# Routing counts from a running scan, tile tables on ScalarE and VectorE, stores spread over more pairs, finer waits

## The chip, the cores and the metric

The kernel runs on one core of a Trainium2 chip. The metric is the device time of one execution in microseconds (us); the median of the kernel before is 890.19 us over three runs.

## The reference, cut to what matters

Three stages run one after the other: causal attention with a decay, a mixture of experts in which each token goes to its best expert, and a feed-forward layer with a maximum over three products.

```python
# attention: 4 batches x 8 heads, 576 tokens, head size 64
scores = q @ k.T / 8 + decay; scores[causal] = -1e9
x = softmax(scores) @ v                      # -> x: 2304 tokens x 512
# experts: 8, hidden width 1024
logits = normed(x) @ normed(expert_emb).T / tau
e = argmax(logits, axis=1)
y = gate[e] * (relu(x @ w1[e]) @ w2[e])
# output layer, hidden width 768
h = max(y @ u1, y @ u2, y @ u3); out = h @ w_out
```

## The kernel before

The five engines run programs written out by hand, and every wait is a semaphore. Each stage is a function that returns one program per engine; an engine runs `attention`, then `routing`, then `experts`, then `output`.

**Attention** goes over 16 pairs of heads. In each pair TensorE runs nine steps of scores, transposes and value products. SyncE loads the operands of the pairs to come: `qk_raw` (queries and keys), `v_sb`, `vT_sb`, and the two rows of decay sums per head that become the last rows of `kl` (from `cum_dram`, 4.5 KB). From pair 8 on, `later_work(n)` of SyncE's program, with n = pair - 8, puts further transfers between those: parts of the attention result `xall` go to `x_dram`, and the first expert's weights come in `raw`. For pair n + 8 the sequence is: qk of the second head, then `later_work(n)`, then v of the second head, then the next pair's `kl` rows. One store of three whole blocks is 768 KB, one of three half blocks 384 KB, one piece of weights 512 KB.

**Routing** starts when the last value product is done. Tokens lie as 18 blocks of 128 (`NC` = 18, one token per partition); `onehot` marks each token's expert. VectorE must find for each token its place in a list sorted by expert, in which each expert starts on a whole tile of 128 places (`NT` = 25 tiles). TensorE counts: `before` (ones above the diagonal) times `onehot` gives the number of tokens of that expert ahead within the block, `ones` times `onehot` the number in each block. VectorE copies the counts, scans them over blocks, rounds up to tiles by going through int32 and a shift, and gets `pos`; it splits `pos` by another shift into a tile and a row. The list is then turned round by a product of two 0/1 tables on TensorE: `row_hot` (18 x 128, VectorE) and `tile_token` (`tile_hot` times the two parts of the token number, GpSimd). The result `token_at` says which token stands where. GpSimd gathers the first tile's rows by it, TensorE transposes them (`m_psX`), ScalarE copies them to `m_x_high`, and the experts' products begin. ScalarE meanwhile squares the second nine blocks of `xall` (for the norms), converts four pieces of weights, and takes a square root and an exponential, each after a table load.

**Experts** works through 25 tiles: up product, ReLU, transposes, down product in `psY`; ScalarE's `y_copy` copies `psY` to `y` and issues its store. At the last tile this copy and this store stand in ScalarE's program ahead of `x_high`, the first copy of the output stage.

**Output** takes groups of three tiles: `step` makes `psU` for six pieces f and the maximum of three products as `h_high` and `h_low`; `down` multiplies them with the output weights in `psD`. `down` of the last group is the end of the kernel; it begins with a wait on all six pieces of `h_low`.

Of the kernel before, what the change touches and what calls it, by code (L numbers as in the profile page):

```python
# [23 lines left out]
I32 = mybir.dt.int32  # L24
# [7 lines left out]
P = 128  # L32
# [3 lines left out]
BIG = 3.0e38  # L36

# [13 lines left out]
def build(nc, qk, v, vT, f, emb, tau, w1, w2, wf, out):  # L51
# [26 lines left out]
    with ExitStack() as top:  # L78
# [34 lines left out]
        with ExitStack() as early:  # L113
# [8 lines left out]
            d.onehot = shared("onehot", [P, d.NC, d.E], BF16)  # L122
# [5 lines left out]
            d.token_no = shared("token_no", [P, d.NC, 2], BF16)  # L128
# [64 lines left out]
def attention(nc, d, sem):  # L193
# [45 lines left out]
    with ExitStack() as ctx:  # L239
# [90 lines left out]
        def sync(sp):  # L330
# [32 lines left out]
            def later_work(n):  # L363

                if n < 3:
                    sp.wait_ge(x_done, NP)
                    store_blocks(sp, 3 * n, 3 * n + 3, 0, DM)
                if n == 4:
                    sp.wait_ge(x_done, NP + 2 * n)
                    for m in range(3):  # L370
                        store_blocks(sp, BS + 3 * m, BS + 3 * m + 3, 0, DM // 2)
                if n == 6:
                    sp.wait_ge(x_done, NP + 2 * n)
                    store_blocks(sp, BS, 2 * BS, DM // 2, DM * 3 // 4)
                if 1 <= n <= d.QW:
                    load_expert(sp, d, 0, 0, n - 1)
# [37 lines left out]
        def gpsimd(pool):  # L414
# [71 lines left out]
            for out, pattern, step in ((d.tile_no[:, :, :], [[1, d.NT], [0, E]], 0), (d.row_no[:, :], [[1, P]], 0),  # L486
                                       (d.all_tiles[:, :], [[1, d.NT]], 0),
                                       (d.token_no[:, :, 0], [[1, d.NC]], 0),
                                       (d.token_no[:, :, 1], [[0, d.NC]], 1)):
                nc.gpsimd.iota(out, pattern, base=0, channel_multiplier=step,  # L490
                               allow_small_or_imprecise_dtypes=True).then_inc(const_ready, 1)
            pool.wait_ge(const_ready, 6)
            nc.gpsimd.affine_select(out=d.before[:, :], in_=d.ones[:, :], compare_op=ALU.is_gt, fill=0.0, base=0,
                                    pattern=[[1, P]], channel_multiplier=-1).then_inc(const_ready, 1)
            pool.wait_ge(const_ready, 7)
# [10 lines left out]
        def vector(dve):  # L506
# [195 lines left out]
            finish_x(NP - 1)  # L702

        def scalar(act):
# [27 lines left out]
            def square(n, count):  # L732

                act.wait_ge(squared, count)
                nc.scalar.activation(junk[:, :].unsqueeze(1), d.xall[:, ds(n, 1), :], ACT.Square,
                                     accum_out=d.ssq[:, ds(n, 1)]).then_inc(squared, 1)
# [38 lines left out]
            act.wait_ge(x_done, NH)  # L775
            for n in range(BS, 2 * BS):
                square(n, n + 1)
# [147 lines left out]

def sum_logits(nc, d, first, last, heads):
# [5 lines left out]
def first_greatest(nc, d, dve, low, high, chain):  # L932
# [14 lines left out]
    nc.vector.tensor_tensor(d.onehot[:, low:high, :], rank, row(first), ALU.is_equal).then_inc(d.onehot_ready, 1)  # L947
# [21 lines left out]
def routing(nc, d, sem):  # L969
    NC, E, NT = d.NC, d.E, d.NT  # L970
    logits, top, rank, onehot = d.logits, d.top, d.rank, d.onehot
    ones, before, tile_no, row_no, all_tiles, token_no = d.ones, d.before, d.tile_no, d.row_no, d.all_tiles, d.token_no
    QC = NC // 3
    norm_done, shifted, exps_done = sem("norms_done"), sem("shifted"), sem("route_exps_done")
    chain, counts_done = sem("r_chain"), sem("counts_done")
    pos_ready, gate_ready, tables_ready = d.pos_ready, d.gate_ready, d.tables_ready
    split_ready, row_hot_ready = sem("pos_split_ready"), sem("row_hot_ready")
    tile_hot_ready, tile_token_ready = sem("tile_hot_ready"), sem("tile_token_ready")
    inverse_done, token_at_ready = sem("inverse_done"), sem("token_at_ready")
    with ExitStack() as ctx:  # L980
# [9 lines left out]
        zeros = sb("r_zeros", [P, NC * E])  # L990
        count = sb("count", [P, E, NC])
        upto = sb("upto", [P, E, NC])
        place = sb("place", [P, E, NC])
        total = sb("total", [P, E])
        total_i = sb("total_i", [P, E], I32)
        ntiles = sb("ntiles", [P, E])
        tiles = sb("tiles", [P, E])
# [5 lines left out]
        tile_i = sb("tile_i", [P, NC], I32)  # L1003
        tile_of = sb("tile_of", [P, NC])
        tile_of_b = sb("tile_of_b", [P, NC], BF16)
        row_of = sb("row_of", [P, NC], BF16)
# [5 lines left out]
        token_parts = sb("token_parts", [P, 2, NT])  # L1012
        psC = ps("r_psC", [P, 512])
        psB = ps("r_psB", [P, 512])
        psI = ps("r_psI", [P, 512])

        def by_expert(x):
            return x.rearrange("p n e -> p e n")
# [10 lines left out]
        def gpsimd(pool):  # L1029

            pool.wait_ge(d.const_ready, 7)
            pool.wait_ge(tile_hot_ready, 1)
            for i in range(2):
                nc.gpsimd.tensor_tensor(tile_token[:, :, i, :], tile_hot[:, :, :], row(token_no[:, :, i], NT),
                                        ALU.mult).then_inc(tile_token_ready, 1)
# [7 lines left out]
        def vector(dve):  # L1043
            links = [0]

            def link(ins):
# [5 lines left out]
            dve.wait_ge(d.const_ready, 7)  # L1052
            nc.vector.tensor_tensor(shift[:, :, :], logits[:, :, :], row(top[:, :], E), ALU.subtract)
            link(nc.vector.memset(zeros[:, :], 0.0))

            dve.wait_ge(counts_done, 1)
            link(nc.vector.tensor_copy(count[:, :, :], by_expert(psC[0:P, 0:NC * E].rearrange(
                "p (n e) -> p n e", e=E))))
            link(nc.vector.tensor_tensor_scan(upto[:, :, :].rearrange("p e n -> p (e n)"),
                                              count[:, :, :].rearrange("p e n -> p (e n)"), zeros[:, :], 0.0,  # L1060
                                              ALU.add, ALU.add))
            link(nc.vector.tensor_tensor(place[:, :, :], upto[:, :, :], count[:, :, :], ALU.subtract))
            link(nc.vector.tensor_tensor(total[:, :], upto[:, :, NC - 1], place[:, :, 0], ALU.subtract))

# [691 lines left out]
```

## Time and profile before

| | us |
|---|---|
| three runs | 890.87, 886.77, 890.19 |
| median | 890.19 |
| profiled execution: time | 892.33 |
| profiled execution: span of the trace | 890.5 |
| TensorE busy | 846.0 |

The profiled execution is one run under the profiler; its time is 1.8 us more than its span and 2.1 us more than the median. All positions below are us from the start of its span.

### The profile page before, as it was taken

To read this page: it belongs to the slowest core of one execution; us is meant where nothing else is said; L and a number is where in the kernel's file an instruction comes from. 1 tells how busy PE (TensorE), PEld (TensorE's weight loads), DVE (VectorE), ACT (ScalarE), POOL (GpSimd) and SP (SyncE) were. 2 spreads that over 40 slices of the span, in tenths; PEclk is the share of its full clock that TensorE was granted. 3 is DMA by queue.
4 is the path that set the end of the run, shared out by engine and by line. 5 is a ranking of instruction groups with operands and counts; after the bars stand their busy time and mean duration, and the time that the engine had idled before them with its cause. 6 is when DMAs were issued, how large, how long until landed. Compare 5 with 4: busy or idle time off the path is not lost.

```text
span 890.5 us, 16588 instructions
## 1 busy us (share of the span) xinstructions
PE 846.0 (95%) x4964; PEld 770.3 (87%) x4965; DVE 423.0 (48%) x929; ACT 351.6 (39%) x678; POOL 263.9 (30%) x269
## 2 busy tenths in 40 slices
PE   4999999998659999999999999899999999999997
PEld 3999999998548888888888888699999999999995
DVE  5777777776895826538874000145131312213120
ACT  4666667675654433344343443233211212122111
POOL 3433333543235545545655433301010100000000
PEclk9999999998859999999999999899999999999999
DMA  6656557882555636346665110423010100000001
GB/s 163 207 127 152 128 129 202 229 216 70 158 180 174 198 108 213 108 151 202 195 204 187 37 47 24 121 82 107 35 37 35 36 16 21 1 36 1 36 1 36
DMA packets 53126, 98.16 MB, mean 110 GB/s; under 512 B 23704, under 2 KB 27160, under 8 KB 53088
## 3 DMA queue, kind: packets, MB, share of 16 engines
q1 hardware_dynamic: 46048, 79.83, 30.8%
q0 software_dynamic: 3440, 11.27, 4.3%
q10 hardware_dynamic: 3600, 6.56, 2.0%
q8 instruction: 23, 0.38, 0.2%
q14 instruction: 15, 0.12, 0.0%
HBM read 79.67 MB, written 17.97 MB: 110 GB/s over the span
## 4 chain that ended last, share of the span: by engine, by line
PE 94%; DVE 2%; DMA 2%; ACT 1%; issue 1%; SPq 0%; ACTq 0%; DVEq 0%
PE m_psH L1404 16%; PE m_psY L1404 16%; PE o_psU L1652 9%; PE o_psU L1653 9%; PE o_psU L1654 9%; PE psO L868 7%; PE psT L846 5%; PE psS L823 3%; PE o_psD L1652 3%; PE o_psD L1653 3%; PE o_psD L1654 3%; PE psO L863 2%; PE psS L824 2%; PE m_psT L1431 2%; PE psT L878 2%; PE m_psX L1394 1%
## 5 line engine op out<-in xcount | busy, mean ns | idle before, releaser
L1404 PE MATMUL m_psH<-wexp,m_x_high 128*128 x400 | 103.9, 403 | 1.0 <-ACT m_x_high L1341 1.0
L720 ACT ACTIVATE prob<-negs,rowmin 128x128 f32<-128x128 f32 (+2 forms) x144 | 83.4, 580 | 39.7 <-DVE rowmin L548 22.3
L1404 PE MATMUL m_psY<-wexp,m_h_high 128*128 x400 | 97.9, 397 | 1.2 <-ACT m_h_high L1352 1.2
L1652 PE MATMUL o_psU<-x_high,wb_high 128*128 128x384 f32 x288 | 97.6, 339 | 0.0
L952 DVE TENSOR_TENSOR wexp<-raw,wexp 128x1024 fp32r<-128x1024 f32 x60 | 96.3, 1610 | 1.9
L1654 PE MATMUL o_psU<-x_high,wb_low 128*128 128x384 f32 x288 | 96.3, 334 | 0.0
L1653 PE MATMUL o_psU<-x_low,wb_high 128*128 128x384 f32 x288 | 96.2, 334 | 0.0
L1300 POOL TENSOR_TENSOR m_h_low<-hT,m_h_high 128x512 fp32r<-128x512 f32 x48 | 74.7, 1577 | 72.1 <-ACT hT L1353 72.1
L1404 PEld LDWEIGHTS m_psH<-wexp,m_x_high 128*128 128x128 f32 x400 | 74.6, 192 | 16.7 <-issue 1.6
L1404 PEld LDWEIGHTS m_psY<-wexp,m_h_high 128*128 128x128 f32 x400 | 73.4, 188 | 16.1 <-issue 1.4
L1243 DVE CAST wexp<-raw 128x1024 fp32r<-128x1024 f32 x56 | 51.6, 921 | 71.5 <-PE m_psY L1404 71.4
L868 PE MATMUL psO<-v_sb,pT 128*128 128x73 f32 x576 | 75.3, 267 | 0.0
L868 PEld LDWEIGHTS psO<-v_sb,pT 128*128 128x128 f32 x576 | 71.8, 192 | 0.7
L1593 ACT ACTIVATE h_high<-max_so_far 128x384 fp32r<-128x384 f32 x36 | 18.9, 525 | 133.0 <-DVE max_so_far L1622 133.0
L430 POOL TENSOR_TENSOR kl<-qk_raw,kh 64x576 fp32r<-64x576 f32 x32 | 46.7, 1459 | 80.1 <-DVE qs L529 69.0
L846 PE MATMUL psT<-ident,prob 128*128 128x128 f32 x384 | 67.3, 278 | 0.4 <-issue 0.4
L823 PE MATMUL psS<-kh,qs 128*128 128x256 f32 (+2 forms) x128 | 53.8, 421 | 13.9 <-DMA kl<-cum_dram 13.9
L548 DVE CUSTOM_DVE_ANT_0 negs<-psS,later 128x128 f32<-128x128 f32 (+3 forms) x128 | 59.7, 486 | 6.3 <-PE psS L824 2.1
L1360 ACT ACTIVATE y<-m_psY 128x512 f32 (+1 forms) x25 | 15.0, 599 | 112.7 <-PE m_psY L1404 112.7
L1625 DVE TENSOR_TENSOR h_low<-max_so_far,h_high 128x384 fp32r<-128x384 f32 x36 | 20.1, 559 | 82.3 <-ACT h_high L1593 82.3
L1173 POOL DMA_INDIRECT y_gathered<-ys_dram,token_pos x18 | 18.1, 1005 | 135.9 <-PE o_psX L1645 120.7
L1618 DVE TENSOR_TENSOR max_so_far<-o_psU,max_so_far 128x384 f32<-128x384 f32 x36 | 20.0, 556 | 76.7 <-PE o_psU L1654 76.7
(192 smaller groups left out, 1796.0 us busy)
## 6 DMA issues: line engine op xcount, KB each, us to landing
raw<-in_w SPq DMA_DIRECT2D x64, 512.0 KB, 4.9
qk_raw<-in_qk SPq DMA_DIRECT2D x64, 288.0 KB, 4.3
ys_dram<-y ACTq DMA_DIRECT2D x25, 256.0 KB, 2.0
vT_sb<-in_vT SPq DMA_DIRECT2D x16, 288.0 KB, 3.8
raw<-in_wf SPq DMA_DIRECT2D x6, 768.0 KB, 4.5
v_sb<-in_v SPq DMA_DIRECT2D x32, 128.0 KB, 2.5
out_rows_dram<-out_rows SPq DMA_DIRECT2D x16, 256.0 KB, 2.0
x_dram<-xall SPq DMA_DIRECT2D x3, 768.0 KB, 5.6
```

Of the source, the lines that this page charges most:

```text
L548: nc.vector.tensor_tensor_reduce(out=o, in0=a, in1=m, scale=1.0, scalar=BIG, op0=ALU.add, op1=ALU.min, accum_out=rowmin[b][:, :]).then_inc ...
L720: nc.scalar.activation(prob[b][:, 0:keys_of[b]], negs[b][:, :], ACT.Exp, bias=rowmin[b][:, :], scale=-1.0).then_inc(exp_done, 1)
L823: nc.tensor.matmul(o, qs[:, p, q_block[p](u)], kh[:, p, 0:w], start=True, stop=False)
L846: last = nc.tensor.transpose(psT[:, bank, at:at + P], prob[b][:, j * P:(j + 1) * P], d.ident[:, :])
L868: last = nc.tensor.matmul(psO[:, p, at:at + W], pT[b][:, j * P:(j + 1) * P], v_sb[:, p, j, :], start=(j == 0), stop=(j == b))
L952: eng.tensor_tensor(low, d.raw[:, q, :], high.bitcast(F32), ALU.subtract).then_inc(d.pieces_split, 1)
L1243: nc.vector.tensor_copy(high, d.raw[:, q, :]).then_inc(d.pieces_high, 1)
L1300: nc.gpsimd.tensor_tensor(hl[:, half, :], hT[:, half, :], hh[:, half, :].bitcast(F32), ALU.subtract).then_inc(h_lo, 1)
L1404: return nc.tensor.matmul(out, rows[:, c, :], cols, start=start, stop=stop)
L1652: nc.tensor.matmul(out, ah, bh, start=(c == 0), stop=False)
L1653: nc.tensor.matmul(out, ah, bl, start=False, stop=False)
L1654: last = nc.tensor.matmul(out, al, bh, start=False, stop=(c == len(pairs) - 1))
```

## The change

It has four parts.

1. **SyncE's later work.** Of the three half-block stores of n = 4 one moves to n = 5. The weights' pieces, one each at n = 1 to 4, come at n = 1, n = 2 and two at n = 3.
2. **Routing.** VectorE scans `onehot` along the blocks (`seen`), and TensorE multiplies the scan, so the sums over blocks come out of TensorE. Rounding to tiles is done by adding and subtracting a large number (`TO_TILES`), so that no int32 is used. `row_hot` is made block by block, 18 instructions of 128 columns with a per-partition number. One half of `tile_token` is made by VectorE, the other by ScalarE between two squares; GpSimd makes none. The last head's normalisation of `xall` goes from VectorE (`finish_x`) to ScalarE, as six instructions. `shift` is computed later. Four more constants are set by GpSimd in the second pair of heads.
3. **Last expert tile.** The copy of `psY` goes from ScalarE to VectorE, its store from ScalarE's queue to SyncE's.
4. **Last `down`.** In its first of three blocks TensorE waits for each piece of `h_low` apart.

```diff
@@ SyncE, later_work
-                if n == 4:
-                    sp.wait_ge(x_done, NP + 2 * n)
-                    for m in range(3):
+                if n in (4, 5):
+                    sp.wait_ge(x_done, NP + 8)
+                    for m in range(2 * (n - 4), min(2 * (n - 4) + 2, 3)):
                         store_blocks(sp, BS + 3 * m, BS + 3 * m + 3, 0, DM // 2)
-                if 1 <= n <= d.QW:
-                    load_expert(sp, d, 0, 0, n - 1)
+                for q in {1: (0,), 2: (1,), 3: (2, 3)}.get(n, ()):
+                    load_expert(sp, d, 0, 0, q)
@@ ScalarE, attention, after square(BS - 1, BS)
-            act.wait_ge(x_done, NH)
-            for n in range(BS, 2 * BS):
-                square(n, n + 1)
+            act.wait_ge(parts_done, 1)
+            for a in range(2):
+                nc.scalar.activation(d.xall[rows, BS + 2 * FULL, last_head], o[rows, a, 0:D], ACT.Copy,
+                                     scale=rsum[rows, 1, a:a + 1])
+            for n in range(FULL):
+                last = nc.scalar.activation(d.xall[:, BS + FULL + n, last_head], o[:, n + 2, 0:D], ACT.Copy,
+                                            scale=rsum[:, 1, n + 2:n + 3])
+            last.then_inc(x_done, 1)
@@ routing, VectorE
+            nc.vector.tensor_tensor_scan(seen[:, 1:1 + E * NC], hot, hot, 0.0, ALU.add, ALU.max
+                                         ).then_inc(seen_ready, 1)
+            dve.wait_ge(bounds_done, 1)
+            first, total = psE[:, 0:E], psE[:, E:2 * E]
+            link(nc.vector.tensor_scalar(rounded[:, :], total, P / 2 - 0.5, TO_TILES, ALU.add, ALU.add))
...
-                nc.vector.tensor_tensor(row_hot[:, at, :], row(row_of[:, at], P), col(row_no[:, :], QC),
-                                        ALU.is_equal).then_inc(row_hot_ready, 1)
+                for n in range(i * QC, (i + 1) * QC):
+                    last = nc.vector.tensor_scalar(row_hot[:, n, :], row_no[:, :], row_of[:, n:n + 1], None, ALU.is_equal)
+                last.then_inc(row_hot_ready, 1)
+                if i == 0:
+                    dve.wait_ge(tile_hot_ready, 1)
+                    nc.vector.tensor_tensor(tile_token[:, :, 0, :], tile_hot[:, :, :], row(block_no[:, :], NT), ALU.mult
+                                            ).then_inc(block_ready, 1)
@@ routing, ScalarE
+            act.wait_ge(d.x_done, d.NH)
+            for n in range(NC // 2, NC):
+                if n == NC - LATER:
+                    act.wait_ge(tile_hot_ready, 1)
+                    nc.scalar.activation(tile_token[:, :, 1, :], tile_hot[:, :, :], ACT.Copy, scale=d.part_no[:, :]
+                                         ).then_inc(part_ready, 1)
+                square_block(nc, d, act, n, n + 1)
@@ routing, TensorE
-            nc.tensor.matmul(psC[0:P, 0:NC * E], ones[:, :], hot, start=True, stop=True)
-            nc.tensor.matmul(psB[0:P, 0:NC * E], before[:, :], hot, start=True, stop=True
+            nc.tensor.matmul(psR[:, 0:E * NC], before[:, :], onehot[:, :, :].rearrange("p e n -> p (e n)"),
+                             start=True, stop=False)
+            pe.wait_ge(seen_ready, 1)
+            nc.tensor.matmul(psE[:, 0:E], ones[:, :], seen[:, 0:E * NC:NC], start=True, stop=True)
+            nc.tensor.matmul(psE[:, E:2 * E], ones[:, :], seen[:, NC:1 + E * NC:NC], start=True, stop=False)
+            nc.tensor.matmul(psE[:, E:2 * E], d.minus[:, :], seen[:, 0:E * NC:NC], start=False, stop=True
+                             ).then_inc(bounds_done, 1)
+            nc.tensor.matmul(psR[:, 0:E * NC], ones[:, :], seen[:, 0:E * NC], start=False, stop=True
@@ experts, VectorE (last tile) and SyncE
+            dve.wait_ge(down_done, NT + 1)
+            nc.vector.tensor_copy(y[:, (NT - 1) % 2, :], psY[:, :]).then_inc(y_copied, 1)
+            sp.wait_ge(y_copied, NT)
+            sp.dma_start(d.ys_dram[(NT - 1) * P:NT * P, :], y[:, (NT - 1) % 2, :]).then_inc(y_stored, 16)
@@ experts, ScalarE
-            y_copy(NT - 1)
@@ output, TensorE, down
-                count(pe, h_lo, g * K2 + K2)
+                last = isinstance(g, int) and g == NG - 1
+                if not last:
+                    count(pe, h_lo, g * K2 + K2)
...
+                             (lambda f: count(pe, h_lo, g * K2 + f + 1)) if last and i == 0 else None
```

SyncE's order in pair 12 (n = 4) before: the stores and the piece of weights (`raw`) stand between qk of the second head and the v and `kl` loads.

```order
L307 DMA qk_raw<-in_qk 64x1152 x2
L327 DMA x_dram<-xall 128x3x256 x3
L184 DMA raw<-in_w 128x1024
L312 DMA v_sb<-in_v 128x4x64
L314 DMA v_sb<-in_v 64x64
L322 DMA kl<-cum_dram 2x576
```

The same place now, from pair 12 to the third store in pair 13:

```order
L313 DMA qk_raw<-in_qk 64x1152 x2
L333 DMA x_dram<-xall 128x3x256 x2
L318 DMA v_sb<-in_v 128x4x64
L320 DMA v_sb<-in_v 64x64
L328 DMA kl<-cum_dram 2x576
L313 DMA qk_raw<-in_qk 64x1152 x2
L328 DMA kl<-cum_dram 2x576
L318 DMA v_sb<-in_v 128x4x64
L320 DMA v_sb<-in_v 64x64
L313 DMA qk_raw<-in_qk 64x1152 x2
L333 DMA x_dram<-xall 128x3x256
```

No weights come in pair 12 any more and one store less; pair 11 now has `raw` twice where it had it once.

VectorE after the second `onehot`, now; in the kernel before, 27 instructions stand between `onehot` and `row_hot`, of which 21 lie between `r_psC`'s copy and `tile_hot`, that copy counted.

```order
L1064 SCALAR_TENSOR_TENSOR seen<-onehot 128x144
L1069 TENSOR_SCALAR rounded<-r_psE 128x8
L1070 SCALAR_TENSOR_TENSOR tiles_before<-rounded,to_tiles 128x8
L1072 TENSOR_TENSOR base<-tiles_before,r_psE 128x8
L1074 TENSOR_TENSOR place<-r_psR,base 128x144
L1076 TENSOR_TENSOR place<-place,onehot 128x144
L1077 TENSOR_REDUCE pos<-place 128x18
L1078 TENSOR_SCALAR pos_rounded<-pos 128x18
L1079 TENSOR_SCALAR tile_start<-pos_rounded 128x18
L1081 SCALAR_TENSOR_TENSOR row_of<-pos_rounded,pos 128x18
L1084 TENSOR_TENSOR tile_hot<-tile_start,all_tiles 128x450
L1089 TENSOR_SCALAR row_hot<-row_no,row_of 128x128 x6
```

Between the scan and `tile_hot` nine instructions are left; twelve more `row_hot` follow behind VectorE's half of `tile_token`.

ScalarE from the end of attention to the first expert tile, now:

```order
L787 ACTIVATE xall<-psO,rsum 64x64 x2
L790 ACTIVATE xall<-psO,rsum 128x64 x4
L944 ACTIVATE rows,ssq<-xall 128x512 x5
L1136 ACTIVATE tile_token<-tile_hot,part_no 128x18x25
L944 ACTIVATE rows,ssq<-xall 128x512 x4
L1142 ACTIVATE wexp<-raw 128x1024 x4
L1145 ACT_TABLE_LOAD
L1145 ACTIVATE norm<-ssq 128x18
L1147 ACT_TABLE_LOAD
L1147 ACTIVATE expo<-shift 128x144
L1363 ACTIVATE m_x_high<-m_psX 128x512
```

Before, nine squares (`rows,ssq`) ran in one piece, and the `xall` and `tile_token` rows were not on this engine; the rest is the same.

## Rows read from the trace of the kernel before

**Rows 1.** The page: busy time, share of the span, instructions.
```profile
PE 846.0 (95%) x4964; PEld 770.3 (87%) x4965; DVE 423.0 (48%) x929; ACT 351.6 (39%) x678; POOL 263.9 (30%) x269
```

**Rows 2.** Timeline of SyncE's queue: start, duration, what (around pair 12).
```profile
165.05 0.59 SPq L327 DMA_DIRECT2D x_dram<-xall  x1
165.68 0.49 SPq L184 DMA_DIRECT2D raw<-in_w  x1
...
181.10 0.57 SPq L312 DMA_DIRECT2D v_sb<-in_v  x1
...
191.47 1.95 SPq L327 DMA_DIRECT2D x_dram<-xall  x3
193.47 1.45 SPq L184 DMA_DIRECT2D raw<-in_w  x1
...
198.65 0.44 SPq L322 DMA_DIRECT2D kl<-cum_dram  x1
...
212.92 0.58 SPq L312 DMA_DIRECT2D v_sb<-in_v  x1
...
226.12 0.58 SPq L312 DMA_DIRECT2D v_sb<-in_v  x1
```

**Rows 3.** Timeline of TensorE there; in brackets idle before it and its releaser.
```profile
202.36 0.57 PE L823 MATMUL psS<-kh,qs 128*128 128x256 f32 x1 [2.01 <-DMA kl<-cum_dram]
```

**Rows 4.** Windows: length, busy per engine, granted clock, DMA share, GB/s.
```profile
203.00:205.00 2.00, 1.60 (x7) 1.23 (x6) 0.53 (x4) 1.39 (x3) 0.97 (x2) 0.50 0.13 50
...
570.00:576.00 6.00, 2.83 (x17) 2.41 (x16) 1.98 (x3) 2.28 (x4) 4.45 (x5) 0.78 0.61 183
576.00:586.00 10.00, 10.00 (x49) 10.00 (x48) 1.67 (x3) 2.07 (x3) 1.22 (x2) 0.79 0.27 76
...
873.00:878.00 5.00, 5.00 (x16) 3.96 (x15) 0.00 (x0) 0.00 (x0) 0.00 (x0) 0.66 0.00 0
```

**Rows 5.** Timeline of VectorE in routing.
```profile
236.97 0.19 DVE L570 TENSOR_TENSOR logit_parts<-psO,rsum 128x32 f32<-128x32 f32 x1
...
238.52 0.23 DVE L947 TENSOR_TENSOR onehot<-rank,first 128x72 bf16<-128x72 f32 x1
...
240.43 0.46 DVE L1059 TENSOR_TENSOR_SCAN upto<-count,r_zeros 128x144 f32<-128x144 f32 x1
...
245.48 0.63 DVE L1088 TENSOR_TENSOR tile_hot<-tile_of_b,all_tiles 128x450 bf16<-128x450 bf16 x1
...
250.97 0.19 DVE L1097 SCALAR_TENSOR_TENSOR token_at<-token_parts 128x25 uint32<-128x25 f32 x1
```

**Rows 6.** One line of the kernel: minimum, median, maximum ns, first and last start.
```profile
L1093 DVE TENSOR_TENSOR row_hot<-row_of,row_no x3: 952/1691/1697, 246.0 to 248.5; 128x768 bf16<-128x768 bf16 x3
```

**Rows 7.** Timeline of GpSimd in routing.
```profile
246.26 3.13 POOL L1034 TENSOR_TENSOR tile_token<-tile_hot,token_no 128x450 bf16<-128x450 bf16 x2 [14.06 <-DVE tile_hot L1088]
251.46 1.16 POOL L922 DMA_INDIRECT rows<-x_dram,token_at  x1 [2.07 <-DVE token_at L1097]
```

**Rows 8.** Timeline of TensorE in routing.
```profile
238.90 0.28 PE L1144 MATMUL r_psC<-onehot,ones 128*128 128x144 bf16 x1 [2.87 <-DVE onehot L947]
...
255.15 1.09 PE L1394 MATMUL m_psX<-ident,rows 128*128 128x128 f32 x4 [4.46 <-DMA rows<-x_dram,token_at]
```

**Rows 9.** Timeline of ScalarE in routing.
```profile
239.71 0.63 ACT L735 ACTIVATE rows<-xall 128x512 f32<-128x512 f32 x1 [4.40 <-DVE xall L582]
...
246.37 3.88 ACT L1133 ACTIVATE wexp<-raw 128x1024 fp32r<-128x1024 f32 x4
...
253.33 0.32 ACT L1138 ACTIVATE expo<-shift 128x144 f32<-128x144 f32 x1 [0.25 <-DVE shift L1116]
256.27 0.60 ACT L1341 ACTIVATE m_x_high<-m_psX 128x512 fp32r<-128x512 f32 x1 [2.61 <-PE m_psX L1394]
```

**Rows 10.** Timelines of TensorE and ScalarE behind the last expert tile.
```profile
569.89 1.04 PE L1645 MATMUL o_psX<-ident,y_gathered 128*128 128x128 f32 x8
...
570.09 0.60 ACT L1360 ACTIVATE y<-m_psY 128x512 f32<-128x512 f32 x1 [4.66 <-PE m_psY L1404]
...
571.12 1.08 ACT L1570 ACTIVATE x_high<-o_psX 128x512 fp32r<-128x512 f32 x2 [0.44 <-PE o_psX L1645]
```

**Rows 11.** Timeline of TensorE ahead of the last `down`.
```profile
870.02 0.34 PE L1654 MATMUL o_psU<-x_high,wb_low 128*128 128x384 f32 x1
872.23 0.50 PE L1652 MATMUL o_psD<-wo_high,h_high 128*128 128x512 f32 x1 [1.86 <-DVE h_low L1625]
872.56 0.40 PE L1653 MATMUL o_psD<-wo_low,h_high 128*128 128x512 f32 x1
```

More of the change, by code:

```diff
@@ L946, in first_greatest @@
     dve.wait_ge(chain, 4)
-    nc.vector.tensor_tensor(d.onehot[:, low:high, :], rank, row(first), ALU.is_equal).then_inc(d.onehot_ready, 1)
+    nc.vector.tensor_tensor(d.onehot[:, :, low:high].rearrange("p e n -> p n e"), rank, row(first), ALU.is_equal).then_inc(d.onehot_ready, 1)
 def piece_low(eng, d, q, high, low):
@@ L1029, in gpsimd @@
         def gpsimd(pool):
[L1031 to L1035, printed above, removed]
             pool.wait_ge(token_at_ready, 1)
@@ new lines, in vector @@
+            first, total = psE[:, 0:E], psE[:, E:2 * E]
+            link(nc.vector.tensor_scalar(rounded[:, :], total, P / 2 - 0.5, TO_TILES, ALU.add, ALU.add))
+            link(nc.vector.tensor_tensor_scan(tiles[:, 1:1 + E], rounded[:, :], d.to_tiles[:, :], 0.0, ALU.add,
+                                              ALU.subtract))
+            link(nc.vector.tensor_tensor(base[:, :], tiles[:, 0:E], first, ALU.subtract))
+            dve.wait_ge(counts_done, 1)
+            link(nc.vector.tensor_tensor(place[:, :, :], psR[:, 0:E * NC].rearrange("p (e n) -> p e n", n=NC),
+                                         row(base[:, :], NC), ALU.add))
@@ new lines, in vector @@
+            link(nc.vector.tensor_tensor(place[:, :, :], place[:, :, :], onehot[:, :, :], ALU.mult))
+            link(nc.vector.tensor_reduce(pos[:, :], place[:, :, :].rearrange("p e n -> p n e"), AX.X, ALU.add))
+            link(nc.vector.tensor_scalar(pos_rounded[:, :], pos[:, :], P / 2 - 0.5, TO_TILES, ALU.subtract, ALU.add))
+            nc.vector.tensor_scalar(tile_start[:, :], pos_rounded[:, :], TO_TILES, None, ALU.subtract
+                                    ).then_inc(split_ready, 1)
@@ L1099, in vector @@
+            nc.vector.scalar_tensor_tensor(out=d.token_at[:, :], in0=psI[:, 0:NT], scalar=float(P),
+                                           in1=token_low[:, :], op0=ALU.mult, op1=ALU.add
                                            ).then_inc(token_at_ready, 1)
-            nc.vector.tensor_scalar(d.tiles_upto[:, :], tiles[0:1, :], 1.0, None, ALU.add).then_inc(tables_ready, 1)
-            nc.vector.tensor_scalar(d.stores_needed[:, :], tiles[0:1, E - 1:E], 16.0, None, ALU.mult
+            nc.vector.tensor_scalar(d.tiles_upto[:, :], tiles[0:1, 1:1 + E], 1.0 / P, 1.0, ALU.mult,
+                                    ALU.add).then_inc(tables_ready, 1)
@@ L1111, in vector @@
                 nc.vector.tensor_copy(to, of).then_inc(pos_ready, 1)
+            link(nc.vector.tensor_tensor(shift[:, :, :], logits[:, :, :], row(top[:, :], E), ALU.subtract))
             dve.wait_ge(norm_done, 1)
@@ L1647, in turn, with products @@
                 last.then_inc(xT_done, 1)
-            def products(out, pairs):
+            def products(out, pairs, ready=None):
                 for c, (ah, al, bh, bl) in enumerate(pairs):
+                    if ready is not None:
+                        ready(c)
                     nc.tensor.matmul(out, ah, bh, start=(c == 0), stop=False)
```

130 lines of the change are left out of this document (57 added, 73 removed).

## The prediction

> **What bounds the kernel now.** I read the page's busy line first: TensorE is busy 95% of the span and no other engine half of it [rows 1]. So a change can save time only where TensorE is idle or where it runs at its lower clock, and I looked for those places with the list of waits, the windows with the granted clock, and then the timelines of each place. There are four, and the change touches all of them.
>
> Place one is in attention, at 200 us: TensorE stands 2.01 us for the decay rows in `kl` [rows 3], and then its granted clock is 0.50 (1.2 GHz of 2.4) [rows 4]. Place two is routing, from 238.9 to 255.15, in which TensorE does almost nothing and waits on VectorE, GpSimd and a gather [rows 8]. Place three is the change from experts to output at 570 us, where the clock is 0.78 and then 0.79 in the two windows [rows 4]. Place four is the last `down`: 1.86 us of idle for `h_low` [rows 11], and after it a window of 5 us at clock 0.66 [rows 4].
>
> **Part 1, SyncE's later work.** In pair 12 SyncE puts out three stores of 384 KB and 512 KB of weights, 1.66 MB on top of the regular loads; the issues alone take 1.95 and 1.45 us, far above the 0.49 of the same piece of weights in the pair with n = 1 [rows 2]. The `kl` rows go out at 198.65 behind them, and TensorE resumes only at 202.36 [rows 2, 3]. What this costs in all is read from SyncE's clockwork: its v loads wait for a value product of each pair, so they mark pairs. From 212.92 to 226.12 one undisturbed pair is 13.20 us; from 181.10 to 212.92 two pairs take 31.82, which is 31.82 - 26.40 = 5.4 us too long [rows 2]. 2.0 of it is the wait, the other 3.4 is mostly work at clock 0.50.
>
> With the change pair 12 carries 768 KB, pair 13 384 KB, pair 11 1,024 KB. The pair of n = 1 carries 768 KB of stores and 512 KB of weights, 1.28 MB, from 165.05 on, and its issues are not held up [rows 2]; the pairs around it show no wait for `kl` (the one on rows 3 is the only one between 150 and 236). All three new loads are below that one. So I take the whole 5.4 as gone. Bounds: 0 (the stall stays) to 5.4. It is a stall of one profiled execution, and I assume that most timed ones have it.
>
> **Part 2, routing.** The front: `parts_done` comes at 236.97 + 0.19 = 237.2, `onehot` ends at 238.75, both unmoved [rows 5].
>
> VectorE. The scan takes 0.46 as the scan of the same width does [rows 5], to 239.25. TensorE answers about 0.15 after its input (238.90 behind 238.75) and a product takes 0.28 [rows 5, 8]; three narrow ones overlap, so VectorE goes on at about 239.85. Then nine instructions. Before, 20 stood from the scan at 240.43, that one counted, to `tile_hot` at 245.48, 0.253 each [rows 5]: 9 x 0.253 = 2.3. `tile_hot` runs from 242.1 to 242.75, against 245.48 before.
>
> `row_hot`. Before: three instructions of 768 columns, of which the shortest took 0.95 and the median 1.69, while GpSimd made `tile_token` from 246.26 to 249.39 [rows 6, 7]. Now 18 of 128 columns. No row has this form. Upper bound 0.253 each, the price of a chained instruction, 4.6 in all; lower bound nothing. I take 0.15, near 0.95 / 6 = 0.16, because they are not chained: 2.7. VectorE's half of `tile_token` is as wide as `tile_hot`, 0.63 [rows 5]. That ends at 242.65 + 2.7 + 0.63 = 246.0. Before, the last `row_hot` ended at 250.2 and `token_at` at 251.16, 0.96 later [rows 5, 6]. So `token_at` is there at 246.95, 4.2 us earlier; with the bounds, 2.3 to 6.9 earlier.
>
> A rule of the Trainium skill speaks against this step: page "VectorE: DVE Perf Modes", section on the TRN2 errata, says that every SBUF instruction carries a fixed cost and that one should work on 512 elements or more, as small tiles pay it each time. By its formula 18 x (58 + 128)/0.96 ns would be 3.5 us as against 2.6 for three wide ones, but the same page's tier table lets a one-source instruction on bf16 take four elements per cycle, and then it is 18 x 94 ns = 1.7 (both estimates from that page). The shortest wide row, 0.95, agrees with one element per cycle. With 3.5 or 1.7 in place of 2.7 the result below is the same, for the reason in the next paragraph.
>
> ScalarE. The gather is issued 0.30 behind `token_at`, and `m_psX` starts at 255.15, 3.99 behind 251.16 [rows 5, 7, 8]; so `m_psX` would start at 250.95 and end at 252.05. But `m_x_high` stands behind everything else on ScalarE. New there: six normalisations of 64 columns from 237.2, each at most the 0.32 of `expo`, 0 to 1.9 in all [rows 9]; I take 1.4, to 238.6. Squares come every (246.37 - 239.71)/9 = 0.74 [rows 9]; five end at 242.3. Then the wait for `tile_hot`, 242.75 + 0.1, and 0.6 for its half of `tile_token` (a square as wide takes 0.63): 243.45. TensorE gets it before VectorE's half, so it holds up nothing. Four squares end at 246.4, where they ended before. From there the list is unchanged up to `expo`, which can start 0.25 earlier, since it no longer waits for `shift` (VectorE reaches `shift` 4 us earlier) [rows 9]: it ends at 253.4. `m_x_high` starts then, against 256.27: **2.9 us** saved. ScalarE and no longer VectorE ends this stage; bounds 2.3 (`row_hot` at its upper price: `m_psX` ends 253.9) to 3.4 (normalisations free and `tile_hot` earlier).
>
> What is late next: the first products still come at the lower clock, only earlier. The stores of `xall` start with `x_done`, about a microsecond earlier; GpSimd's four constants go on an engine with 30% load [rows 1] and cost nothing there unless TensorE were waiting for `kl` early in attention, which no row shows.
>
> **Part 3, last expert tile.** Eight transposes start at 569.89 and take 1.04, so the first four are done at about 570.4; ScalarE, busy with `y` until 570.69 and with its store's issue, starts `x_high` at 571.12 [rows 10]. Freed of both it starts at 570.5: **0.6** saved. VectorE's copy from 570.1, some 0.7 long as ScalarE's is 0.60 [rows 10], is over before it is wanted for `x_low`, 0.6 behind `x_high`. Were it late, the gain would be 0.3. SyncE's store has nothing behind it that is due.
>
> **Part 4, last down.** The last `psU` product starts at 870.02 and such products follow each other at half their length, 0.17, so the next could start at 870.19. Fifteen of the first block's 18 need only pieces that are long there and take 15 x 0.23 = 3.4 us, longer than the 2.04 to 872.23 [rows 11]. The idle time goes: 2.0. The 5 us at 0.66 behind it [rows 4] are 3.4 us at half clock, in which 1.7 is lost; this fall came only behind the idle time, so I take it as gone too. **3.7** together; bounds 2.0 (clock falls anyway) to 3.7.
>
> **Sum.** 5.4 + 2.9 + 0.6 + 3.7 = 12.6. The profiled time of 892.33 becomes 879.7; the median shown is 2.1 below that execution, and I forecast 890.19 - 12.6 = **877.6 us**.
>
> **Rivals.**
> *The stall in attention stays* (20%). Pair 12 still has 768 KB in 1 KB rows, and pair 11 has 1 MB of weights now ahead of v and `kl`. Against it: n = 1 carries more and is clean [rows 2]. It gives 877.6 + 5.4 = 883.0; half of it, a wait without the fall of the clock, 879.6. It is also the case where timed runs don't have the stall.
> *The clock holds at 570 us too* (8%). The shorter idle time could spare the lower clock there: at 0.78 over 6 us and 0.79 over 10, at most 6 x 0.22 + 10 x 0.21 = 1.3 + 2.1 = 3.4 us is lost, less where TensorE was idle anyway; I take 2.7 [rows 4]. It gives 875. Against it: of the 6.00 - 2.83 = 3.2 us of idle in the first window 2.6 remain.
> *ScalarE or the narrow instructions eat routing's gain* (6%). If each of the 18 took 0.4, or the six normalisations went in series at 0.8, `m_x_high` would be where it was: 880.5.
> *Slower* (2%). The bursts of transfers are only moved: if the double load in pair 11 and the stores in pairs 12 and 13 each made a stall as the old one, three times 5.4 = 16.2 stands against the 12.6, and the kernel is at 893.8. The point from which it decides is the third stall; two give 888.4.
> *The sum as it stands*: 64%.
>
> **How the numbers follow.** Likeliest is 877.6, its own range 875.5 to 880. For the whole I add the stall's case up to 883.5 and half of the clock's case: 874.8 to 883.5. A measurement of this kernel can tell about 0.5%, 4.5 us, from no change. Faster by more than that is below 885.7: the first four cases and nearly all of their spread, 0.91. Within it 0.06: the stall stays and one more term fails. Slower 0.03.
>
> **What would show it.** Right: no idle of TensorE on `kl` and clock 1.0 from 190 to 236; the nine chained instructions at about 0.25; `row_hot` at 0.1 to 0.2 each; `token_at` some 4 us earlier relative to `onehot`, and `m_x_high` directly behind `expo`; `x_high` 0.5 behind the last `psY` product; no idle and no clock below 1.0 in the last 20 us. Wrong: a wait on `kl` in pair 11, 12 or 13, a gather that lands late behind the stores, or a clock that falls in the last `down` without idle time.

## The result, and the profile after

The changed kernel takes 878.12 us (877.21 to 879.16, 4 runs) against 889.48 (886.77 to 890.87, 4 runs): ratio 0.9872, 95% interval 0.985 to 0.9895. The forecast was 877.6. The profiled execution went from 892.33 to 877.21, 15.1 less, which is 3.8 more than the medians differ by. Where that comes from is the main question for the experiments.

I followed the order of the prediction. The waits of TensorE after the change: engine and line, what it waited for, total us, times, longest.

```profile
PE psS L838 <- DMA kl<-cum_dram: 12.0, 1, 12.0
PE m_psX L1415 <- DMA rows<-x_dram,token_at: 4.4, 1, 4.4
PE r_psI L1167 <- DVE tile_token L1093: 4.3, 1, 4.3
...
PE m_psH L1425 <- ACT m_x_high L1363: 1.9, 1, 1.9
```

The last of these was shorter before:

```profile
PE m_psH L1404 <- ACT m_x_high L1341: 1.0, 1, 1.0
```

One wait on `kl` is left, the start of the kernel; the one of [rows 3] is gone, and so is the wait on `h_low` of [rows 11]. The wait on `m_x_high`, which is ScalarE's, has grown from 1.0 to 1.9. In attention and in the last `down` the windows with the granted clock read as follows (to be held against [rows 4]); it is 1.00 in every window from 190 to 233 and from 850 to 869.

```profile
196.00:206.00 10.00, 10.00 (x85) 9.71 (x83) 8.64 (x34) 6.97 (x16) 6.07 (x7) 1.00 0.53 136
...
858.00:863.00 5.00, 5.00 (x25) 4.27 (x24) 1.11 (x2) 0.53 (x1) 0.00 (x0) 1.00 0.00 0
```

VectorE and ScalarE in routing, which answer to [rows 5, 9]; start, duration, what, idle before it:

```profile
233.66 0.46 DVE L969 TENSOR_TENSOR onehot<-rank,first 128x72 bf16<-128x72 f32 x1
234.22 0.46 DVE L1064 TENSOR_TENSOR_SCAN seen<-onehot 128x144 bf16<-128x144 bf16 x1
235.03 0.17 DVE L1069 TENSOR_SCALAR rounded<-r_psE 128x8 f32<-128x8 f32 x1 [0.34 <-PE r_psE L1157]
...
237.26 0.63 DVE L1084 TENSOR_TENSOR tile_hot<-tile_start,all_tiles 128x450 bf16<-128x450 bf16 x1
237.80 1.06 DVE L1089 TENSOR_SCALAR row_hot<-row_no,row_of 128x128 bf16<-128x128 bf16 x6
238.78 0.62 DVE L1093 TENSOR_TENSOR tile_token<-tile_hot,block_no 128x450 bf16<-128x450 bf16 x1
239.32 2.04 DVE L1089 TENSOR_SCALAR row_hot<-row_no,row_of 128x128 bf16<-128x128 bf16 x12
...
242.10 0.18 DVE L1097 SCALAR_TENSOR_TENSOR token_at<-r_psI,token_low 128x25 uint32<-128x25 f32 x1
```

```profile
232.33 0.63 ACT L787 ACTIVATE xall<-psO,rsum 64x64 f32<-64x64 f32 x2 [1.88 <-DVE logit_parts L580]
232.97 0.93 ACT L790 ACTIVATE xall<-psO,rsum 128x64 f32<-128x64 f32 x4
...
237.92 0.67 ACT L1136 ACTIVATE tile_token<-tile_hot,part_no 128x450 bf16<-128x450 bf16 x1 [0.25 <-DVE tile_hot L1084]
...
246.81 1.28 ACT L1147 ACT_TABLE_LOAD   x1
248.10 0.32 ACT L1147 ACTIVATE expo<-shift 128x144 f32<-128x144 f32 x1
248.33 0.58 ACT L1363 ACTIVATE m_x_high<-m_psX 128x512 fp32r<-128x512 f32 x1
```

`token_at` starts 8.44 behind `onehot` where it started 12.45 behind it: 4.0 us earlier, and the forecast was 4.2. `m_x_high` has no idle time before it: it follows `expo` at once, while `m_psX` was done at 247.35 (TensorE row below). So ScalarE's list of work ends the stage, 1.0 us behind the transposes.

```profile
246.26 1.09 PE L1415 MATMUL m_psX<-ident,rows 128*128 128x128 f32 x4 [4.41 <-DMA rows<-x_dram,token_at]
249.23 3.77 PE L1425 MATMUL m_psH<-wexp,m_x_high 128*128 x8 [1.88 <-ACT m_x_high L1363]
```

To add up the stages I took seven positions from the timelines of each profile: the second `onehot`, the first `m_x_high`, the first transpose of the output stage (`o_psX`), its first product (`psU`), the first maximum (`max_so_far`), the first product of the last `down` (`psD`), the end. The last columns are distances from the position before.

| profile | time | onehot | to m_x_high | to o_psX | to psU | to max | to last psD | to end |
|---|---|---|---|---|---|---|---|---|
| before | 892.33 | 238.52 | 17.75 | 313.62 | 4.83 | 7.03 | 290.48 | 18.27 |
| changed | 877.21 | 233.66 | 14.67 | 313.34 | 4.24 | 4.53 | 288.45 | 16.61 |
| difference | | -4.86 | -3.08 | -0.28 | -0.59 | -2.50 | -2.03 | -1.66 |

The differences sum to -15.0. Four terms are those of the forecast. The -2.50 is not: behind the last expert tile the granted clock was 0.78 and 0.79 in the windows of [rows 4], and is 1.00 now.

```profile
566.00:576.00 10.00, 10.00 (x58) 10.00 (x59) 2.62 (x4) 2.77 (x4) 2.69 (x3) 1.00 0.40 119
```

### The profile page after: what moved, and what is told of

Same layout as the page of the kernel before. It is cut to its first block, busy times and chain, and to the rows that moved or that the text cites. A ratio compares the mean times of both kernels' runs of the same rounds, so it can differ in the third digit from the quotient of the medians.

```text
span 875.5 us, 16605 instructions
## 1 busy us (share of the span) xinstructions
PE 838.3 (96%) x4967; PEld 762.8 (87%) x4968; DVE 420.1 (48%) x931; ACT 353.0 (40%) x684; POOL 263.5 (30%) x271
## 4 chain that ended last, share of the span: by engine, by line
PE 95%; ACT 2%; DVE 2%; DMA 1%; issue 1%; POOL 0%; ACTq 0%; DVEq 0%
PE m_psH L1425 16%; PE m_psY L1425 16%; PE o_psU L1675 9%; PE o_psU L1677 9%; PE o_psU L1676 9%; PE psO L883 7%; PE psT L861 5%; PE psS L838 3%; PE o_psD L1677 3%; PE o_psD L1676 3%; PE o_psD L1675 3%; PE psS L839 2%; PE psO L878 2%; PE m_psT L1452 2%; PE psT L893 2%; PE m_psX L1415 1%
## 5 line engine op out<-in xcount | busy, mean ns | idle before, releaser
L1261 DVE CAST wexp<-raw 128x1024 fp32r<-128x1024 f32 x56 | 53.8, 961 | 69.0 <-PE m_psY L1425 69.0
L838 PE MATMUL psS<-kh,qs 128*128 128x256 f32 (+2 forms) x128 | 53.0, 414 | 12.6 <-DMA kl<-cum_dram 12.0
```

The lines of the kernel that those rows point to most:

```text
L838: nc.tensor.matmul(o, qs[:, p, q_block[p](u)], kh[:, p, 0:w], start=True, stop=False)
L1261: nc.vector.tensor_copy(high, d.raw[:, q, :]).then_inc(d.pieces_high, 1)
```

## The experiments

Ten edited kernels, e1 to e10, and then both kernels again, e11 and e12, ran beside the kernel before in three sets: e1 to e4, e5 to e8, e9 to e12. Each ratio is to the kernel before's runs of the same set (33, 11 and 9 of them).

**One part at a time.** The edits are the four parts of the diff above, each put alone into the kernel before.

```diff
 e1: part 1 alone (later_work: stores 2 + 1, weights at n = 1, 2, 3, 3)
 e2: part 2 alone (routing)
 e3: part 3 alone (y copied by VectorE, stored by SyncE)
 e4: part 4 alone (a wait per piece of h_low)
```

> The kernel before with part 1 alone (stores over pairs 12 and 13, weights at n = 1, 2, 3, 3). My theory (the kl stall in pair 12 is the cause of 5.4 us, and every timed run has it): no wait of TensorE on kl after the start, granted clock 1.0 from 190 to 226, 4.9 to 5.4 us faster than the kernel before. Rival (the stall belongs to the profiled execution and is smaller in most timed ones): the profile is as clean, but the timed runs are only 2 to 4 us faster. Second rival (transfers are only moved): a wait on kl in pair 11 or 13, less than 2 us faster.

> The kernel before with part 2 alone (routing). My theory (ScalarE's list ends the stage): m_x_high directly behind expo, 3.0 us earlier than before against the start of onehot, and 3 us faster in time. Rival (the clock of TensorE after routing comes back earlier too): 3.3 to 3.7 us faster. Rival (gain given back behind the first tile, where VectorE's and GpSimd's splitting is late): under 2 us faster.

> The kernel before with part 3 alone (last copy of psY by VectorE, store by SyncE). Theory A (the 0.6 us shorter idle time of TensorE is what keeps its clock up behind the last expert tile): x_high 0.6 us earlier, granted clock 1.0 in the 16 us behind, 3.1 us faster in all. Theory B (the clock there falls or not by chance of the execution, or by what other parts do): 0.6 us faster, clock at 0.8 as in the kernel before.

> The kernel before with part 4 alone (a wait per piece of h_low in the last down). My theory (idle 2.0 us plus 1.7 us of work at the lower clock, which falls only because of the idle time): no idle, clock 1.0 over the last down, 3.7 us faster. Rival (the clock falls there anyway): 2.0 us faster and a window at clock 0.66.

| | median (range, runs) | ratio, 95% | us by the ratio | forecast term |
|---|---|---|---|---|
| part 1, stores and weights | 886.24 (884.75 to 889.73, 12) | 0.9971 (0.9955 to 0.9986) | -2.6 | -5.4 |
| part 2, routing | 886.79 (883.14 to 888.9, 10) | 0.9961 (0.9944 to 0.9978) | -3.5 | -2.9 |
| part 3, last tile's copy | 889.1 (887.05 to 891.94, 12) | 0.9992 (0.9979 to 1.0005) | -0.7 | -0.6 |
| part 4, last down | 886.17 (882.04 to 889.13, 12) | 0.9967 (0.9954 to 0.9979) | -2.9 | -3.7 |

The sum is -9.7, each with some 1.3 us either way, so it neither contradicts the 11.4 of the whole nor confirms it closely. For part 1 neither its theory (4.9 to 5.4 us) nor a rival holds as written: the time is the first rival's, but the profile is not clean, as shown below. The profiles show the mechanisms apart:

| profile | time | onehot | to m_x_high | to o_psX | to psU | to max | to last psD | to end |
|---|---|---|---|---|---|---|---|---|
| part 1 | 886.16 | 234.88 | 17.71 | 313.71 | 4.84 | 4.53 | 290.48 | 18.25 |
| part 2 | 886.92 | 238.74 | 14.67 | 313.69 | 4.84 | 4.53 | 290.48 | 18.25 |
| part 3 | 890.64 | 238.58 | 17.70 | 313.80 | 4.24 | 5.83 | 290.48 | 18.27 |
| part 4 | 882.04 | 234.71 | 17.76 | 313.46 | 4.84 | 4.50 | 288.47 | 16.56 |

Part 2's 3.1 us and part 3's 0.6 stand each in its own row and nowhere else. Part 4 moves the last two columns, 290.48 to 288.47 and 18.27 to 16.56, 3.7 together. All seven profiles without part 4 have 290.5 and 18.2 to 18.3, all seven with it 288.4 to 288.5 and 16.5 to 16.6: taking the idle time away takes the lower clock away with it. The timeline of part 4 alone, `psU` running straight into `psD`:

```profile
863.57 0.33 PE L1656 MATMUL o_psU<-x_high,wb_low 128*128 128x384 f32 x1
863.74 0.39 PE L1654 MATMUL o_psD<-wo_high,h_high 128*128 128x512 f32 x1
```

Two columns don't follow the parts. "To max" is 7.03 before, 5.83 with part 3, 4.5 with parts 1, 2 and 4, which don't touch that place. So the lower clock behind the last expert tile comes in some executions only, and my Theory A of part 3 falls. And "onehot" of part 4 is 234.71, though it has the old transfers: its wait on `kl` was shorter and the clock held.

```profile
201.42 0.38 PE L823 MATMUL psS<-kh,qs 128*128 128x256 f32 x1 [1.13 <-DMA kl<-cum_dram]
```

The window behind it, in the same profile, still has the granted clock at 1.00:

```profile
200.00:210.00 10.00, 8.87 (x71) 8.36 (x71) 6.30 (x22) 5.65 (x14) 2.41 (x4) 1.00 0.47 114
```

So the old transfers cost 1 to 2 us in one execution and over 5 in another. Here there is a wait of 1.1 with the clock at 1.00 behind it; in the kernel before the waits come to 2.4, and the clock is 0.74 from 203 to 213. The second of those two waits was not in the prediction:

```profile
203.97 2.77 PE L863 MATMUL psO<-v_sb,pT_tail 128*128 128x146 f32 x10 [0.40 <-issue]
```

Part 3 alone, which has the old transfers too, has no wait on `kl` there at all and stands at this product only:

```profile
203.72 2.77 PE L863 MATMUL psO<-v_sb,pT_tail 128*128 128x146 f32 x10 [2.35 <-DVE logit_parts L598]
```

In part 1's profile the old stall is gone and a new one is there, 13 us earlier, in front of the value product:

```profile
189.13 1.11 PE L863 MATMUL psO<-v_sb,pT_tail 128*128 128x146 f32 x7 [1.16 <-ACT pT L730]
```

These rows name work of ScalarE or VectorE as what ended the wait. But in part 1's profile ScalarE's copy had ended at 188.38 (its row is `188.00 0.38`), and the product starts there before the `logit_parts` of its step (190.16), so it does not need that either. It also needs the second of the two `v_sb` loads, 16 KB (64x64), which SyncE issues behind the weights. This is how long that small load took from issue to landing in each profile where the product waited, and in some where it did not:

| profile | `v_sb`, 16 KB, issued | us to landing | product starts | idle before it |
|---|---|---|---|---|
| before | 196.19 | 7.6 | 203.97 | 0.40 |
| before again | 196.07 | 7.0 | 203.23 | 0.58 |
| part 2 | 196.24 | 7.5 | 203.92 | 0.82 |
| part 3 | 196.21 | 7.3 | 203.72 | 2.35 |
| part 4 | 195.91 | 6.0 | 202.14 | none |
| part 1, pair 11 | 182.08 | 6.9 | 189.13 | 1.16 |
| e7 below, pair 11 | 181.76 | 7.1 | 189.02 | 1.36 |
| changed, pair 11 | 182.08 | 4.7 | 187.90 | none |

In the six rows with an idle time the product starts about 0.2 us after the landing; in the two without, the load was there before it was wanted. So both the old stall's last wait and the new one are for this load.

**Which half of part 1.**

```diff
 e5: stores 2 + 1, weights at n = 1, 2, 3, 4 as before
 e6: stores 3 at n = 4 as before, weights at n = 1, 2, 3, 3
```

> The kernel before with only the stores spread (two in pair 12, one in pair 13), weights one piece in each of pairs 9 to 12 as before. Theory A (the sum of bytes in one pair makes the stall, 1.66 MB does and 1.28 MB as in pair 9 doesn't): no wait on kl or v, clock 1.0 from 190 to 226, as fast as or faster than part 1 alone, since no pair has two pieces of weights: 2.6 to 4 us faster than the kernel before. Theory B (it is the weights behind the stores): a wait in pair 12 stays, under 1.5 us faster.

> The kernel before with only the weights moved (pairs 9, 10, and two in 11), three stores in pair 12. Theory A (bytes per pair): pair 12 has 1.15 MB and makes no stall, but pair 11's double load can leave the 1.2 us wait of the value product at 189 that part 1 alone showed: 1.5 to 3 us faster. Theory B (the weights are what matters): as part 1 alone, 2.6 us faster.

The stores alone give 884.49 (882.88 to 885.37, 6 runs), ratio 0.994 (0.9923 to 0.9957), 5.3 us; the weights alone 885.38 (884.27 to 887.34, 6 runs), ratio 0.9956 (0.9938 to 0.9973), 3.9 us. Both gains are above what was expected (2.6 to 4, and 1.5 to 3). Either edit cures the old stall, as theory A has it: `onehot` is at 232.96 and 232.92, 5.6 us earlier than in the kernel before. Theory B of the stores, that a wait in pair 12 stays, falls. The stores alone do at least as much as both moved did in the first set (0.9971), and their window shows no idle and no fall of the clock:

```profile
186.00:226.00 40.00, 40.00 (x332) 39.06 (x331) 31.82 (x112) 27.90 (x61) 20.31 (x27) 1.00 0.60 162
```

**Narrow or wide compares.**

```diff
-                for n in range(i * QC, (i + 1) * QC):
-                    last = nc.vector.tensor_scalar(row_hot[:, n, :], row_no[:, :], row_of[:, n:n + 1], None, ALU.is_equal)
+                nc.vector.tensor_tensor(row_hot[:, at, :], row(row_of[:, at], P), col(row_no[:, :], QC),
+                                        ALU.is_equal).then_inc(row_hot_ready, 1)
```

`row_of` is bf16 again for it, as in the kernel before.

> The changed kernel with row_hot as three instructions of 768 columns again. My theory (18 x 0.163 = 2.9 us against 3 x 0.88 = 2.6 undisturbed, and ScalarE ends the stage): token_at 0.3 us earlier, m_x_high not moved, time within 0.3 us of the changed kernel (878.1). Rival (narrow ones are worth their split): token_at 1 us or more later.

877.12 (875.72 to 881.45, 6 runs), ratio 0.9854 (0.9833 to 0.9875). Three wide instructions, with GpSimd quiet, in this kernel's timeline of VectorE:

```profile
238.90 0.95 DVE L1089 TENSOR_TENSOR row_hot<-row_of,row_no 128x768 bf16<-128x768 bf16 x1
...
240.30 1.82 DVE L1089 TENSOR_TENSOR row_hot<-row_of,row_no 128x768 bf16<-128x768 bf16 x2
...
242.87 0.18 DVE L1097 SCALAR_TENSOR_TENSOR token_at<-r_psI,token_low 128x25 uint32<-128x25 f32 x1
```

`token_at` is 8.11 behind `onehot` (234.76) against 8.44 in the changed kernel, 0.3 earlier, and `m_x_high` is 14.66 behind it against 14.67: not moved. What sped `row_hot` up was that GpSimd no longer works beside it, not the split: the same three instructions take 0.95 each here, one every 0.88, and took 0.95, 1.69 and 1.70 before [rows 6], when GpSimd's two products ran beside the second and third [rows 7]. This profile also shows a wait of 1.36 at 189.02 as in part 1 and the lower clock behind the last tile (7.32 to max); it is the 881.45, the slowest of its runs.

**ScalarE's list shortened.** The square root and the exponential go behind the first two copies of the first expert tile, VectorE's norms behind its four splits.

```diff
             x_copy(0)
+            gates()        # Sqrt of ssq, wait for shift, Exp
             relu(0)
@@ routing, VectorE: the four piece_low go ahead of dve.wait_ge(norm_done, 1)
```

> The changed kernel with ScalarE's square root and exponential (and their table loads) behind the first copies of the first expert tile, and VectorE's norms behind its four splits of weights. My theory (ScalarE's list is the last thing that m_x_high waits for): m_x_high starts when m_psX is done, 1.0 us earlier against onehot, 1.0 us faster than the changed kernel, so about 877.1. Rival (the exponential now delays the first ReLU, which stands behind it): no gain.

The place is as expected: `m_x_high` 13.69 behind `onehot`, 0.98 less, and now with idle time before it that ends with `m_psX`.

```profile
247.13 0.60 ACT L1365 ACTIVATE m_x_high<-m_psX 128x512 fp32r<-128x512 f32 x1 [2.10 <-PE m_psX L1418]
247.62 0.59 ACT L1366 ACTIVATE xT<-m_psX 128x512 f32<-128x512 f32 x1
248.23 1.28 ACT L1146 ACT_TABLE_LOAD   x1
```

How much of it is left at the first `o_psX` can't be told finely: that is 327.46 behind `onehot`, and 328.01 to 328.30 in the changed kernel's two profiles, e7 and e9, so 0.55 to 0.8 less. The time of 878.86 (875.05 to 880.28, 6 runs), ratio 0.9877 (0.9854 to 0.9899), can't tell it from the changed kernel's.

**Together, and the two kernels again.** e9 is the changed kernel with one piece of weights in each pair; e10 adds the wide compares and the late exponential to it.

```diff
 e9: changed kernel, and
-                for q in {1: (0,), 2: (1,), 3: (2, 3)}.get(n, ()):
-                    load_expert(sp, d, 0, 0, q)
+                if 1 <= n <= d.QW:
+                    load_expert(sp, d, 0, 0, n - 1)
 e10: e9 with the edits of e7 and e8
```

> The changed kernel with its stores spread as they are, but the weights one piece each in pairs 9 to 12 as in the kernel before. My theory (the two pieces in pair 11 leave a wait of 1.2 us at 189 in some executions, as in the profiles of part 1 alone and of the wide kernel): no such wait, 1.5 us faster than the changed kernel in the same call, less scatter. Rival (the difference between stores spread alone, 0.994, and both moved, 0.9971, is scatter between executions): equal within 0.5 us.

> The previous one with row_hot as three wide instructions and with the square root and exponential behind the first copies of the first expert tile. My theory: token_at 8.1 us behind onehot, m_x_high 13.4 us behind onehot (0.3 less than with the gates alone moved), 0.8 us faster than the previous one and 2 us faster than the changed kernel. Rival (the first ReLU or x_low waits, or the clock comes back later by as much): equal to the previous one.

> The changed kernel again, to stand beside the two above in one call: 878 us. A second profile of it shows whether the clock behind the last expert tile holds in each execution (theory: no, it falls in some for 3 to 7 us) and whether the 1.2 us wait at 189 comes in some.

> The kernel before again, for a second profile: the wait on kl in pair 12 is there, between 1 and 2.4 us, with or without the fall of the clock behind it; the last down has its 1.86 us of idle and its fall of the clock; the clock behind the last expert tile falls or not.

| | median (range, runs) | ratio, 95% |
|---|---|---|
| e9, single loads | 877.3 (876.61 to 877.57, 4) | 0.9855 (0.983 to 0.988) |
| e10, all three edits | 875.7 (874.97 to 876.18, 5) | 0.9835 (0.9814 to 0.9857) |
| changed kernel again | 876.83 (876.79 to 878.66, 4) | 0.9857 (0.9831 to 0.9883) |
| kernel before again, one execution | 891.66 | |

e10 beats both: each of its five runs is below each run of the changed kernel in the set (876.18 against 876.79), by 1.1 us in the median, where 2 were expected; that is 14 us or 1.65% below the kernel before. Which of its edits brings this is not separated. e9 shows no gain of its own (877.3 against 876.83), so my theory that single loads are worth 1.5 us is not borne out: its profile has no wait at 189 and one of 0.3 us on `kl` (12.4 in two waits, the longest 12.1). The changed kernel's second profile has neither the wait at 189 nor the lower clock behind the last expert tile (4.51 to max), so for this kernel it leaves open how often either comes. In e10 `m_x_high` is 13.43 behind `onehot`, as forecast 0.3 less than with the gates alone.

The kernel before again has the stall, as expected: 1.40 on `kl`, then 0.58 on the small `v_sb` load, in TensorE's timeline.

```profile
201.92 0.38 PE L823 MATMUL psS<-kh,qs 128*128 128x256 f32 x1 [1.40 <-DMA kl<-cum_dram]
203.23 1.90 PE L863 MATMUL psO<-v_sb,pT_tail 128*128 128x146 f32 x10 [0.58 <-ACT pT L730]
```

Its windows show a shorter fall of the clock behind the stall than in the first profile (0.83 against 0.74 over the same ten us), and the lower clock behind the last expert tile:

```profile
203.00:213.00 10.00, 9.77 (x67) 9.57 (x68) 4.48 (x15) 5.42 (x14) 1.58 (x4) 0.83 0.32 76
570.00:586.00 16.00, 12.83 (x61) 12.41 (x60) 3.89 (x7) 4.42 (x8) 5.39 (x6) 0.79 0.39 116
```

## Why the prediction came out, point by point

**The sum.** Forecast -12.6; the medians moved by 11.4 in the first result and by 889.68 - 876.83 = 12.9 in the last set. Both are in the range. That 878.12 lies only 0.5 from 877.6 is in part luck: the largest term, alone, gave half its size in time, and the scatter between sets, 1.5, is three times that distance.

**Part 1** was the largest term and the one with the weakest size. What is shown is that three stores and a piece of weights in pair 12 make the stall, and that moving either ends it. The size fits the profile: 5.4 forecast, and `onehot` 5.6 earlier with the stores alone. The account of the stall had two errors. The `kl` rows that TensorE waited for are not those issued at 198.65 but the ones before them, issued at 196.96; the trace puts the wait of 2.01 down to that issue and none to the later one.

```profile
196.19 0.73 SPq L314 DMA_DIRECT2D v_sb<-in_v  x1
196.96 0.44 SPq L322 DMA_DIRECT2D kl<-cum_dram  x1
```

And the last thing to arrive was not `kl` but the 16 KB of `v_sb` issued just ahead of it: it landed at 203.8, and had `kl` been there in time TensorE would have stood at the value product, as it did for 2.35 us in part 3's profile. The forecast holds all the same, because the change takes the transfers away from both loads.

That most timed executions have the stall was assumed. The five profiles with the old transfers have `onehot` at 238.52, 238.74, 238.58, 237.38 and 234.71, those without a stall at 232.9 to 233.7. So four of five lose about 4 to 6 us, one 1 to 2; and part 1 alone gives back only 2.6 (1.2 to 4.0) in time.

The step that failed is "all three new loads are below that one": I compared bytes per pair, and 1.02 MB of weights in pair 11 is not safe though 1.28 MB of stores and weights is. With two pieces of weights ahead of it the small `v_sb` load took 3.9 to 4.8 us to land in four profiles and 6.9 and 7.1 in two, with one piece 2.3 to 3.1 in the eight others. So it is later in every execution with the double load, and past the point where it is wanted, with a wait of 1.2 to 1.4 us at 189, in two of six (part 1 alone and e7). The stores alone give the 5.3 that I had put on the whole part. In the changed kernel itself both profiles were clean, so how much the double load costs there stays open; e9 couldn't tell it from nothing. Why e1 gained 1.3 us less than e6, which has the double load too, is not shown either; their intervals overlap.

**Part 2** was forecast at 2.9 and is 3.08 in the profile, 3.5 (2.0 to 5.0) in time. Its steps: nine chained instructions from 235.03 to 237.26, 2.23, forecast 2.3; the first six `row_hot` take 0.163 each ((238.78 - 237.80)/6), forecast 0.15; six normalisations from 232.33 to 233.90, 1.57, forecast 1.4; `m_x_high` directly behind `expo`. Two things were missed, and ScalarE's being the last hid both: `onehot`, written transposed in bf16, takes 0.46 in place of 0.23 [rows 5], and the sum for `tile_token` starts from 242.65 where `tile_hot` had been put to end at 242.75. That ScalarE ends the stage is shown by e8: with two of its instructions moved away `m_x_high` starts 0.98 earlier, when `m_psX` is done. The rule of the Trainium skill (page "VectorE: DVE Perf Modes", section on the TRN2 errata) is that many small instructions pay a fixed cost each, and the traces here agree in direction: for the same 2,304 columns 18 narrow ones take 18 x 0.163 = 2.9 us, three wide ones 3 x 0.88 = 2.6. The two estimates from that page, 3.5 and 1.7, lie on either side of the measured 2.9.

**Part 3** was 0.6 in forecast and profile, 0.7 in time (interval from 0.4 slower to 1.9 faster), so the time alone does not show it and the profile does.

**Part 4** was 3.7 in forecast and 3.7 to 3.8 in every profile that has it, 2.9 (1.9 to 4.1) in time. The 1.7 rests on the step that the clock falls here only behind the idle time: it falls in all seven profiles with the idle time and in none of the seven without.

**The rival at 570 us.** Its saving of 2.5 is in the profile of the changed kernel, and I had left it out of the sum. It isn't an effect that the change is shown to have: "to max" is above 5.8 in before, before again, e3, e5, e6 and e7, and 4.5 in the eight others; with part 3 in two of seven, without it in four of seven. Whether the shorter idle time makes the fall rarer is open. The two profiled executions differ by 15.0 in span: 12.5 of it is in the other columns of the first table, and 2.5 is this fall, which the one had and the other had not. That the medians differ by less fits it, as does the clock on record for each timed run: in the first set the kernel before's 33 runs go from 886.05 at a mean granted clock of 0.985 to 892.0 at 0.978. Which place the clock fell at in a timed run is not on record, so this is argued and not shown.

## What to carry to other kernels

Where all of a kernel's gain lies in idle places of one engine, sum them place by place from the timelines; the three such terms, of parts 2 to 4, held to 0.2 us in the profiles here. A term that hangs on a transfer or on the granted clock should be read from more than one profile before it is put at its full size, and the profile's time from issue to landing should be read for every load that the stalled step needs, since the row names only one of them. And where a transfer queue is relieved in one place, look at what now stands ahead of the next small, urgent load: here splitting the stores was enough, and doubling up the weights left a new wait in two of six profiles.

## What the runs showed of the hardware

An idle time of 1.86 us of TensorE in the last `down` was followed by a fall of its clock in each of the seven profiles that had it. In attention, idle times that come to 2.0 to 2.4 us (2.01 and 0.40; 1.40 and 0.58; 1.23 and 0.82; 2.35 at once) were followed by one in all four profiles that had them, and single ones of 1.13, 1.16 and 1.36 us by none. Behind the last expert tile the same idle times of 1.07 or 1.67 and then 1.50 us were followed by a fall in six profiles and by none in eight.

A load of 16 KB landed 2.3 to 3.1 us after its issue behind one piece of weights of 512 KB, 3.9 to 7.1 us behind two, and 6.0 to 7.6 us behind three stores of 384 KB and one piece.

GpSimd's two products beside VectorE's compares of 768 columns took the second and third of those from 0.95 us to 1.69 and 1.70.
